# Weight loads gated on an attention level, and one batch's diagonal copies moved from ScalarE to VectorE

## What was changed

The SP queue loads four raw weight parts at first; before, it loaded two, then the first chunk's `v` in two parts, then a third weight part and the rest. It now waits until PE has done the fifth level of chunk 0 for both batches, and only then loads the first chunk's `v` in its two parts, the fifth and sixth weight parts, and the rest as before. The copies of `diag` into the matrix for the second batch go from ScalarE to VectorE in every chunk (place 11); the first batch's stay on ScalarE (place 9). The scaling of k by u for chunk 1 goes from the first step of item 0 to place 29 of chunk 0's attention. The splits of the weight parts get new places.

```diff
-STEADY = dict(diag=(9, 11), ..., split=28)
-FIRST = dict(diag=(9, 11), ..., split=25)
-BONUS_AHEAD = 33
+STEADY = dict(diag=(9, None), ..., split=28, bonus=33)
+FIRST = dict(diag=(9, None), ..., split=25, bonus=29)
+SECOND_DIAG = 11
...
-EARLY_HI = {0: (0, 1), 2: (2,), 8: (3,), 14: (4,), 18: (5, 6), 28: (7, 8)}
-EARLY_LO = {13: (0, 1, 2, 3, 4), 17: (5,), 19: (6,)}
-FIRST_HI = {j: (j + 9,) for j in range(NSTEPS - 9)}
-FIRST_LO = {j: (j + 7,) for j in range(NSTEPS - 7)}
+EARLY_HI = {0: (0, 1, 2, 3), 14: (4,), 15: (5,), 21: (6,), 30: (7, 8)}
+EARLY_LO = {13: (0, 1, 2, 3, 4, 5)}
+FIRST_HI = {0: (9, 10), 1: (11,), 2: (12,), 5: (13,), 6: (14,), 7: (15,), 8: (16,), 9: (17,)}
+FIRST_LO = {0: (6, 7), **{j: (j + 7,) for j in range(1, NSTEPS - 7)}}
...
             sp.wait_ge(w_in, 16)
-            raw_load(0)
-            raw_load(1)
+            for s in range(RAW_SLOTS - 2):
+                raw_load(s)
+            sp.dma_start(gcol[:], g_col).then_inc(g_in, 16)
+            sp.wait_ge(lev_done, level_n(0, NM - 1, B - 1))
             for part in range(2):
                 sp.dma_start(v_wide[part], v_first[:, part]).then_inc(v_first_in[part], 16)
-            raw_load(2)
-            sp.dma_start(gcol[:], g_col).then_inc(g_in, 16)
+            for s in range(RAW_SLOTS - 2, RAW_SLOTS):
+                raw_load(s)
             load_v(0)
-            for s in range(3, RAW_SLOTS):
-                raw_load(s)
             load_wr(1)
...
-                if k == BONUS_AHEAD and 0 < q < NQ - 1:
+                if k == plan(q)["bonus"] and q < NQ - 1:
                     bonus_k(q + 1)
...
-                if i == 0:
-                    bonus_k(1)
...
+            def copy_diag(q, c):
+
+                dve.wait_ge(masked, masked_n(q, NM - 1, c))
+                dve.wait_ge(pool_set, 2)
+                if q:
+                    dve.wait_ge(y_done, chunk_n(q - 1, c))
+                for s in range(0, C, T):
+                    last = nc.vector.tensor_copy(amat[s:s + T, c, :, s:s + T], diag[s:s + T, c])
+                last.then_inc(diag_second, 1)
...
                         after_level(q, li, c)
+                if k == SECOND_DIAG:
+                    copy_diag(q, B - 1)
```

More of the change, by code:

```diff
@@ L63 @@
 SLOTS = 3 * NJ
[L65 to L68, removed]
-BONUS_AHEAD = 33
+STEADY = dict(diag=(9, None), r_flat=(13, 13), k_token=15, kt_copy=(15, 16), attend=18, evict=(18, 19),
+              sums=(19, 21), s_update=22, mean=22, inverse=23, newton=25, norm=27, split=28, bonus=33)
+FIRST = dict(diag=(9, None), r_flat=(None, None), k_token=17, kt_copy=(19, 19), attend=16, evict=(17, 18),
+             sums=(None, None), s_update=29, mean=18, inverse=20, newton=22, norm=24, split=25, bonus=29)
 LATER = 1
+SECOND_DIAG = 11
 WARM_FIRST, WARM_LEVEL, WARM_TAIL, WARM_BETWEEN = 16, 3, 0, 8
@@ L242, in build @@
         wide_copied = sem("wide_copied")
-        diag_copied = sem("diag_copied")
+        diag_copied, diag_second = sem("diag_copied"), sem("diag_second")
         repacked = [sem(f"repacked{c}") for c in range(KD)]
@@ L299, in chunk_n, with wait_diag @@
             return q * B + c + 1
+        def wait_diag(queue, q, c):
+            queue.wait_ge(diag_second if c else diag_copied, q + 1)
         def step_n(n, j):
@@ L744, in put_own @@
                 if q:
-                    dve.wait_ge(diag_copied, chunk_n(q - 1, c))
+                    wait_diag(dve, q - 1, c)
                 else:
@@ L981, in attend @@
                 pe.wait_ge(wide_copied, wide_n(q, NL - 1, c))
-                pe.wait_ge(diag_copied, chunk_n(q, c))
+                wait_diag(pe, q, c)
                 if q:
```

## What the kernel has to compute

```python
for t in range(S):                                  # B, H, S, D = 2, 8, 768, 48
    cur = einsum('bhd,bhe->bhde', u * k[t], v[t])
    y[t] = einsum('bhd,bhde->bhe', r[t], state + cur)
    state = w[t][..., None] * state + einsum('bhd,bhe->bhde', k[t], v[t])
x = y.transpose(0, 2, 1, 3).reshape(B * S, H * D)   # 1536 x 384
xn = x / sqrt(mean(x * x, -1) + 1e-6) * g
x = (silu(xn @ w_gate) * (xn @ w_val)) @ w_out      # 384 -> 1536 -> 384
out = ((x @ w_a) * (x @ w_b)) @ w_out2
```

## Where the time went without the edit

| what | value |
|---|---|
| time, median of 3 runs (lowest, highest) | 585.61 us (585.23, 587.0) |
| the profiled execution's own time | 587.03 us |
| its span in the trace | 585.2 us |
| PE busy in the span | 553.8 us (95%) |
| VectorE (DVE), ScalarE (ACT), GpSimd (POOL) busy | 288.5, 245.1, 104.4 us |
| PE busy in 0 to 14, 14 to 25, 25 to 33, 33 to 44 us | 10.52, 6.61, 5.56, 7.85 us |
| first matmul of the first up-projection starts | 41.69 us |

### Its profile

How to read it: one execution, slowest core, us unless ns; L and a number is a source line. 1 busy time by engine, 2 the same in 40 slices (tenths; PEclk the granted TensorE clock), 3 DMA queues, 4 the chain that set the end, 5 groups by cost and what they waited for, 6 DMA issues and landing times.

```text
span 585.2 us, 13911 instructions
## 1 busy us (share of the span) xinstructions
PE 553.8 (95%) x5966; PEld 486.3 (83%) x5966; DVE 288.5 (49%) x533; ACT 245.1 (42%) x533; POOL 104.4 (18%) x132
## 2 busy tenths in 40 slices
PE   7668889999999999999999999999999999999997
PEld 6567778889888898988889998888888888888885
DVE  6487738764595469276835567322141221312211
ACT  2473665365518433753554566221232112321222
POOL 6734420370055015303400000000000000000000
PEclk9799999999999999999999999999999999999999
DMA  7491240102011201210002900000001000010001
GB/s 204 143 302 31 83 123 30 35 3 66 28 35 35 61 3 32 61 35 3 2 4 99 390 2 2 0 1 0 1 1 55 0 1 0 1 54 1 0 2 54
DMA packets 10765, 29.03 MB, mean 50 GB/s; under 512 B 1776, under 2 KB 4688, under 8 KB 9936
## 3 DMA queue, kind: packets, MB, share of 16 engines
q1 hardware_dynamic: 10304, 27.57, 14.7%
q10 hardware_dynamic: 400, 0.58, 0.4%
HBM read 25.29 MB, written 2.36 MB: 47 GB/s over the span
## 4 chain that ended last, share of the span: by engine, by line
PE 73%; DVE 12%; ACT 7%; issue 6%; POOL 1%; DMA 1%; SPq 0%; DVEq 0%; ACTq 0%
PE g_ps L1063 8%; PE v_ps L1063 7%; PE g_ps L1064 7%; PE g_ps L1065 7%; PE v_ps L1065 7%; PE v_ps L1064 7%; PE o_ps L1069 6%; PE o_ps L1063 4%; PE o_ps L1064 4%; PE o_ps L1065 4%; PE o_ps L1070 3%; PE a_ps L944 2%; DVE arena L740 2%; DVE diag L760 2%; DVE arena L804 2%
## 5 line engine op out<-in xcount | busy, mean ns | idle before, releaser
L882 DVE TENSOR_TENSOR hid<-v_ps,hid 128x256 f32<-128x256 f32 (+1 forms) x108 | 55.4, 513 | 200.9 <-PE v_ps L1065 174.0
L694 ACT ACTIVATE h_both<-hid 128x256 fp32r<-128x256 f32 (+1 forms) x108 | 52.7, 488 | 166.1 <-DVE hid L882 165.8
L1063 PE MATMUL g_ps<-x_hi,w_hi 128*128 128x256 f32 (+1 forms) x324 | 105.6, 326 | 7.0 <-ACT hid L676 4.8
L1063 PE MATMUL v_ps<-x_hi,w_hi 128*128 128x256 f32 (+1 forms) x324 | 105.2, 325 | 0.0
L1064 PE MATMUL g_ps<-x_lo,w_hi 128*128 128x256 f32 (+1 forms) x324 | 103.1, 318 | 0.0
L1065 PE MATMUL g_ps<-x_hi,w_lo 128*128 128x256 f32 (+1 forms) x324 | 103.1, 318 | 0.0
L1064 PE MATMUL v_ps<-x_lo,w_hi 128*128 128x256 f32 (+1 forms) x324 | 103.0, 318 | 0.0
L1065 PE MATMUL v_ps<-x_hi,w_lo 128*128 128x256 f32 (+1 forms) x324 | 103.0, 318 | 0.0
L676 ACT ACTIVATE hid<-g_ps 128x256 f32<-128x256 f32 (+1 forms) x108 | 49.1, 454 | 127.9 <-PE g_ps L1065 127.3
L504 POOL TENSOR_TENSOR arena<-arena 112x256 f32<-112x256 f32 x82 | 79.9, 988 | 111.5 <-PE a_ps L944 95.0
L892 DVE TENSOR_TENSOR h_both<-hid,h_both 128x256 fp32r<-128x256 f32 (+1 forms) x108 | 59.0, 546 | 49.5 <-ACT h_both L694 49.1
(11 more groups left out here) (96 smaller groups left out, 686.6 us busy)
## 6 DMA issues: line engine op xcount, KB each, us to landing
x<-wts SPq DMA_DIRECT2D x18, 384.0 KB, 4.8
arena<-wts SPq DMA_DIRECT2D x6, 1152.0 KB, 11.8
arena<-w_t SPq DMA_DIRECT2D x6, 448.0 KB, 4.4
arena<-r_t SPq DMA_DIRECT2D x12, 192.0 KB, 3.6
arena<-v_s SPq DMA_DIRECT2D x6, 384.0 KB, 3.1
arena<-k_t SPq DMA_DIRECT2D x5, 448.0 KB, 5.2
out<-x SPq DMA_DIRECT2D x4, 384.0 KB, 3.4
arena<-v_first SPq DMA_DIRECT2D x2, 384.0 KB, 4.2
```

What stands on the lines that cost most here:

```text
L694: nc.scalar.activation(h_part(i, h_hi), hid[:, i % 2, 0:width(n)], ACT.Copy)\
L882: nc.vector.tensor_tensor(both, v_ps[:, 0:width(n)], both, ALU.mult).then_inc(hid_done, 1)
L1063: nc.tensor.matmul(o, w_hi[w][:, f], hi, start=start, stop=False)
```

## Timing with the edit

Run time went down by 1.3%.

The changed kernel takes 579.14 us (median of 4 runs, 578.04 to 581.20) against 586.31 us before in the same series (585.23 to 587.18): a ratio of 0.9871, with a 95% interval of 0.9835 to 0.9906. The span of the profiled execution went from 585.2 to 577.8 us.

What follows compares the result with a forecast made beforehand. PE is nearly always busy from about 42 us, so gains lie mostly ahead, in a chain through all engines: 585.6 - 6.2 (1.6 + 1.7 + 1.9 + 1.0) + 1.4 (1 + 0.4) = 580.8 us, range 577.5 to 584.3.

Steps and rivals of the forecast that it cites:

- the head: Stretch up to about 42 us, before PE is nearly always busy: four savings expected there, 6.2 us in sum.
- new waits: ScalarE's waits for the fifth to seventh weight parts, now ahead of the squares and the root's users: about 1 us lost.
- the items: Moving 1.5 us from ScalarE to VectorE worth little in steady chunks; may cost 0.4 us in the first item.
- The stall: Head: PE's 3.31 us stand within one run of matmuls while queued weights land; about half goes, 1.6 us.
- The copies in the head: Head: ScalarE's second-batch diagonal copies, directly before the last wide copies, cost nothing on idle VectorE: 1.7 us won.
- The inverse: Head: the mean's inverse waits behind two weight subtractions of 2.99 us on VectorE; some 1.9 us won.
- The bonus scaling: End of head: PE's next level starts 1.22 us late, as four scalings end; running them before the first item wins 1.0 us.

Runs made afterwards that it cites:

- a fourth kernel with the old order: The kernel before with only the seventh weight part split after the root and subtracted in the first step of item 0: 586.56 us, ratio 1.0000.

## Review

### Why the prediction was right, and where it was not

The forecast was 580.8 us, from 577.5 to 584.3, and faster; measured were 579.14 us. The time and the direction held. The sum behind them did not hold term by term: it expected 6.2 us from the head less 1 us for new waits, and a loss of 0.4 us in the items. The head gave 4.25 us, 0.95 us less, and the items gave 3.15 us, 3.55 us more. That the total came within 1.7 us is in part luck: the two errors have opposite signs, and within the head the terms erred both ways.

**The main cause.** The changed kernel starts the second chunk's attention 4.25 us earlier (41.69 against 45.94 us), and most of that is the new places of the weight splits, taken together. With the places alone put back the second chunk's attention starts 3.26 us later, at 44.95 us, and the time is 582.96 us, a ratio to the kernel before of 0.9937 (0.9918 to 0.9956) where the whole change has 0.9871 (0.9835 to 0.9906). In that run's timeline ScalarE and VectorE waited 6.08 and 5.36 us for a part of the weights, the seventh, that had not landed, ahead of the mean's inverse, and two more splits of 1.57 us stood between the norm and the scaling of the next chunk's k. By the timeline the 3.26 us are 1.5 us for these two splits and 1.8 us for the later end of the norm. How much of the 1.8 us is the seventh part's place stays open: with this part alone put back ScalarE waited 4.67 us for it, but the part was there 1.6 us earlier than in that run, the scaling began only 0.2 us later than in the changed kernel, and the time was 579.79 us, a ratio of 0.9880. No run had all the new places without the rest of the change, so what they are worth is shown only beside it.

**The second cause** is the second batch's diagonal copies on VectorE: with them back on ScalarE the time is 581.97 us, a ratio of 0.9899, and the span 1.8 us longer; alone in the kernel before they bring the ratio to 0.9915 (0.9885 to 0.9945). They are worth 2.5 us behind the head (2.3 us in the kernel that has them alone). With them back the second chunk's attention started 0.72 us earlier; that the copies cost this in the head is not shown, since its k landed 0.7 us earlier in that execution.

**The stall** (1.6 us expected). PE stood 3.31 us in the middle of one level's matmuls while weights were landing, and the prediction expected the new order of loads to take away about half of that. This was too small for the stall and too large for the time. The stall went wholly: the first attention matmuls started 4.15 us earlier with the new loads alone. But that kernel's second chunk started only 1.16 us earlier, and it took 586.40 us, a ratio of 0.9974 (0.9952 to 0.9995); with the old loads put back into the changed kernel the second chunk started 1.28 us later and the span grew by 0.6 us. The weights that were queued during the stall now land later: the DMA engines are 100% busy from 24 to 42 us, where they had been 70%, and the seventh part and the next chunk's k are awaited instead. The prediction had priced such waits at 1 us; by these two runs they took some 2 us of the 3.31 in the head.

**The copies in the head** (1.7 us expected, since ScalarE's copies stood directly before the last copies that release the attention matmuls). They did stand on the chain: with them put back the attention matmuls started 1.6 us later (26.50 against 24.95 us). At the end of the head nothing of it was left; with the copies put back the next level even began 0.72 us earlier, at 40.97 us. The step that failed is to add a saving at one link of the chain to the end, while a transfer that does not move stands behind it: in the eleven kernels the load of the second chunk's k was issued anywhere from 28.6 to 34.5 us and always landed between 38.3 and 40.4 us.

**The inverse** (1.9 us expected from freeing it of the subtractions). The mean's inverse stood behind two weight subtractions on VectorE. It came 6.81 us earlier, and 30.94 us is far earlier than needed. Putting the seventh part alone back moved it by 4.48 us and the next level by 0.9 us, and the first item returned that, because VectorE, for which PE waits there, then had one subtraction less: 579.79 us. For this one subtraction the times show no difference between the two places.

**The bonus scaling** (1.0 us expected from scaling the second chunk's k ahead of the first item). Nothing: with it put back the time is 579.00 us. The idle time of 1.22 us ahead of the level did end with the scaling, as the prediction had it, but in the changed kernel the scaling waits for its k, which lands at 39.8 us, as it did before the change (39.7 us).

**The items** (a loss of 0.4 us expected). The prediction judged by the busy times of the second item, PE full and ScalarE at 29.57 of 61.50 us, that moving the copies is worth little, and took VectorE for the limit in the first. Such a share is an average over a stretch in which ScalarE is the limit for a short while: between two hidden activations of the first item it worked 6.49 us without a gap with the copies and 5.34 us without. In the kernel before PE waited 2.10 us at this point, for the copies and for a weight's split that stood in the same step: with the copies moved alone it waited 1.49 us, with the splits moved and the copies back 0.99 us, and in the changed kernel not at all. Of the 3.15 us behind the head, 2.5 us are the copies'; the other 0.6 to 0.7 us is a step in the second item that every other kernel shows too, where the profiled execution of the kernel before had an idle time of 0.47 us put down to "issue" in a run of matmuls. It belongs to no part of the change.

### What to carry to other kernels

Savings on a chain add up only as far as the next thing that does not move with it; before adding them, find the transfers that end last, and see whether they can be issued or land earlier. Keep work that nothing needs yet, as a later weight's split, out of the way of the chain, and test it part by part, since one part's place can turn out to be worth nothing. Judge an engine by the stretch between two results that others wait for, not by its busy share over a stage. Undo each part of a change that has several: here the part that looked largest in the profile, a stall of 3.3 us, was worth the least but one (0.6 us of the span).

### What the hardware showed that was not expected

**PE can stop in the middle of a run of matmuls while a long queue of loads is landing.** In the kernel before, from 17.20 to 20.40 us, PE did nothing, while the DMA engines were 89% busy with the weights. VectorE and GpSimd then waited for PE (3.28 and 3.03 us by the profile) and ScalarE for a weight part (2.71 us), so that they had 0.57 to 0.86 us of work; only PE's wait ended with nothing that the profile shows. The stall was 3.31 us before, 3.31 us with the copies alone, 2.49 us with the old loads in the changed kernel, 1.35 us in a fourth kernel with the old order, and in the seven kernels with the new order at most 0.30 us. The engines' instructions come by DMA too (the profile lists queues of the kind "instruction"), so that PE's were kept from landing is the likely reason. One thing in the traces fits: in the four kernels with the stall a packet of such a queue lies at 17.3 to 18.1 us, and the stall ended 2.2 to 2.5 us behind it; in the seven others the packet lies at 14.1 to 15.1 us. The profile does not say which engine it is for, so the reason is not shown. The Trainium skill, "Runtime: NRT & Kernel Launch", section "Instruction fetch mechanics", says that each sequencer fetches its instructions by a DMA queue of its own and that the cost of this is mostly hidden; the queues of the profile fit the first part, and if the stall is such a fetch, it was not hidden here.

**A wait can cost twice, by the clock.** With the new loads alone, PE waited 2.08 us for ScalarE in the first item, as in the kernel before (2.10 us), but here the granted clock fell behind it (busy time by stretch, columns as above; this kernel, then the kernel before, with the matmul that ended its wait):

```profile
75.85:79.10 3.25, 3.25 (x15) 3.25 (x16) 1.61 (x3) 2.33 (x5) 1.83 (x2) 0.50 1.03 203
```

```profile
77.06 0.36 PE L1063 MATMUL g_ps<-x_hi,w_hi 128*128 128x256 f32 x1 [2.10 <-ACT hid L676]
...
77.05:79.30 2.25, 2.24 (x18) 2.19 (x18) 1.62 (x3) 1.90 (x4) 0.54 (x1) 1.00 1.08 211
```

The same matmuls then took 0.41 us each where they take 0.28 us, and this kernel lost 1.4 us of its lead within that step. The clock was 0.50, the lower of the two levels, 1.2 of 2.4 GHz; the Trainium skill, "TensorE: Matmul & The Clock Gate", section "What's actually happening", names these two levels as the two states to be seen, and the stretches at 0.50 and 1.00 agree. Why the clock fell behind the one wait and not behind the other, equally long, no run shows. With the copies and the splits both moved this wait is gone; with either alone some of it is left (1.49 and 0.99 us). In the changed kernel the clock was 0.54 from 36.60 to 40.30 us, behind PE's wait of 2.88 us, but it cost nothing, as PE then waited 1.00 us for the next level all the same.

**A load's time depends on what is queued beside it.** The same 448 KB, the second chunk's k, landed 5.2 us after issue before and 11.1 us after; queued ahead of two other parts of 384 KB it still took 10.2 us. Broadly, the earlier it was issued the longer it took: in all eleven kernels it landed between 38.3 and 40.4 us.
